# Chunk 0 of a fused attention and expert kernel: order of the weight pieces, place of the fifth weight sum, order of copies and joins in the pairs

**Profile.** The page is one execution under the profiler, slowest core; times in us unless marked ns, Lnnn a source line. Parts: engine busy times, 40 slices in busy tenths (PEclk is TensorE's granted clock), DMA queues, the critical chain, the costliest instruction groups (busy, mean ns, idle before and its releaser), DMA issues.

```text
span 1088.3 us, 20790 instructions
## 1 busy us (share of the span) xinstructions
PE 1033.8 (95%) x6574; PEld 917.9 (84%) x6575; DVE 723.7 (67%) x1570; ACT 578.3 (53%) x1238; POOL 352.3 (32%) x442
## 2 busy tenths in 40 slices
PE   7999999999489999999999999999899999999997
PEld 7999999877378888888898888788789998899996
DVE  7899999776468887887877887886853222622223
ACT  6888888654255665666566557556633222422112
POOL 6888888442621001000100100240342222322222
PEclk9999999999789999999999999999999999999999
DMA  6777788356644426344424543443354111311100
GB/s 201 203 215 203 223 247 264 128 154 232 195 174 170 150 98 213 107 145 166 155 98 146 173 133 111 138 137 118 120 204 126 39 40 42 115 49 52 53 19 21
DMA packets 108106, 151.69 MB, mean 139 GB/s; under 512 B 13694, under 2 KB 83710, under 8 KB 108032
## 3 DMA queue, kind: packets, MB, share of 16 engines
q1 hardware_dynamic: 99248, 127.61, 36.9%
q0 software_dynamic: 8512, 22.79, 5.9%
q10 hardware_dynamic: 272, 0.39, 0.1%
HBM read 123.29 MB, written 30.08 MB: 141 GB/s over the span
## 4 chain that ended last, share of the span: by engine, by line
PE 68%; DVE 10%; ACT 7%; issue 6%; POOL 4%; SPq 1%; DMA 1%; ACTq 0%; POOLq 0%; DVEq 0%
PE twin L2293 13%; PE twin L2356 12%; PE twin L2371 11%; PE twin L2249 7%; PE bank L2249 6%; PE bank L2123 6%; PE bank L2102 2%; PE twin L2090 2%; PE twin L2089 2%; PE bank L2130 2%; ACT g_hi L1181 1%; DVE h_sb L1673 1%; DVE g_sb L1627 1%; PE bank L2317 1%; PE bank L2293 1%
## 5 line engine op out<-in xcount | busy, mean ns | idle before, releaser
L2356 PE MATMUL twin<-xg_both,w_hi 128*128 128x256 f32 x768 | 140.2, 282 | 1.9 <-issue 0.9
L1949 DVE SCALAR_TENSOR_TENSOR g_lo<-twin,g_hi 128x256 fp32r<-128x256 f32 x96 | 40.7, 424 | 144.6 <-ACT g_hi L1286 144.4
L2356 PEld LDWEIGHTS twin<-xg_both,w_hi 128*128 128x128 f32 x768 | 121.9, 188 | 8.7 <-issue 2.3
L1286 ACT ACTIVATE g_hi<-twin 128x256 fp32r<-128x256 f32 x96 | 36.8, 384 | 160.5 <-PE twin L2356 160.3
L1627 DVE CUSTOM_DVE_ANT_0 g_sb<-y_sb,raw 128x512 f32<-128x512 f32 x160 | 117.0, 731 | 7.0 <-DMA raw<-w_gate_rows 2.7
L2293 PEld LDWEIGHTS twin<-raw_r,w_hi 128*128 128x128 f32 x480 | 81.5, 192 | 32.3 <-ACT h_sb L1191 10.7
L2293 PE MATMUL twin<-raw_r,w_hi 128*128 128x256 f32 x480 | 93.9, 288 | 14.2 <-ACT h_sb L1191 9.2
L2356 PE MATMUL twin<-xg_both,w_lo 128*128 128x256 f32 x384 | 107.2, 279 | 0.0
L2293 PEld LDWEIGHTS twin<-x_zone,w_hi 128*128 128x128 f32 x512 | 86.3, 188 | 19.2 <-DVE h_sb L1673 7.6
L2293 PE MATMUL twin<-x_zone,w_hi 128*128 128x256 f32 x512 | 97.7, 284 | 4.7 <-DVE h_sb L1673 4.0
L1176 ACT ACTIVATE turns<-turns 128x512 f32<-128x512 f32 x96 | 60.4, 630 | 61.3 <-DVE turns L1653 31.5
(11 more groups left out here) (290 smaller groups left out, 2864.7 us busy)
## 6 DMA issues: line engine op xcount, KB each, us to landing
w_hi<-sums_scratch SPq DMA_DIRECT2D x40, 512.0 KB, 3.9
w_lo<-sums_scratch SPq DMA_DIRECT2D x40, 512.0 KB, 5.3
raw<-w_expert SPq DMA_DIRECT2D x24, 512.0 KB, 4.5
raw_q<-q_twice SPq DMA_DIRECT2D x31, 384.0 KB, 3.8
raw<-w_dense SPq DMA_DIRECT2D x20, 512.0 KB, 5.9
raw<-w_gate_rows SPq DMA_DIRECT2D x40, 256.0 KB, 4.9
raw_k<-k_twice SPq DMA_DIRECT2D x16, 448.0 KB, 3.9
raw_k<-k_twice SPq DMA_DIRECT2D x16, 416.0 KB, 4.8
```

Source lines behind the costliest of these rows:

```text
L1286: act.activation(h_hi[f % 4], EH_BANK[f % 2][:, 0:TT], ACT.Relu).then_inc(h_hi_made, 1)
L1949: dve.scalar_tensor_tensor(out=h_lo[f % 4], in0=EH_BANK[f % 2][:, 0:TT], scalar=0.0, in1=h_hi[f % 4].bitcast(F32), op0=ALU.max, op1=ALU.su ...
L2356: last = pe.matmul(EH_BANK[f % 2][:, 0:TT], a[:, w], b[:, k, :, :], start=x == 0, stop=x == 3 * KD - 1)
```

**Timings so far.**

| | before |
|---|---|
| median of 3 runs | 1090.77 us (1089.83 to 1091.71) |
| the profiled execution | 1090.25 us, span 1088.3 us |
| PE busy | 1033.8 us, 95% |
| DVE busy | 723.7 us, 67% |
| ACT busy | 578.3 us, 53% |
| POOL busy | 352.3 us, 32% |
| chain that ended last | PE 68%, DVE 10%, ACT 7%, issue 6%, POOL 4%, SPq 1%, DMA 1% |

**Reference program.**

```python
x = attention(q, k, v)                # 4 x 8 heads, 768 positions, window 128, 4 sinks
x = x.transpose(0, 2, 1, 3).reshape(3072, 512)
h = x @ w_in                          # 512 x 2048
y = (h * np.cos(h)) @ w_out           # 2048 x 512
logits = y @ w_gate + modality_bias[modality_id]
e_idx = argmax(logits); gate_w = softmax(logits)[e_idx]
out[mask] = gate_w * (relu(y[mask] @ w1[e]) @ w2[e])   # 8 experts, F = 1024
```

**Modification.** Pieces 16 and 15 change places in the loading order, and the three small constant loads go behind pieces 18 and 19. Sums 0 to 3 are split one block later and, in ScalarE, between a block's turns and its cosine. The fifth sum is split straight into ring slot 0, which `load_sums(0)` filled from DRAM before. GpSimd joins each later sum before it stores the one ahead, and fills the list in DRAM after the sums. The x parts of chunk 1 are split in another order. In the pairs the last `copy_part` stands before `make_whole`, and the last `add_part` before the x parts; `QUOTA` is the same for all chunks.

```diff
--- before.py
+++ after.py
@@ -456,16 +456,28 @@
             return bank[6] if f in (2, FB1 - 1) else H_BANK[f % 2]
 
         SUMMED = (5, 7, 9, 11, 16, 17, 18, 19)
-        SUM_AT = {2: 0, 4: 1, 6: 2, 8: 3, 10: 4, 11: 5, 12: 6, 13: 7}
-        QUOTA = [(2 if c > 1 else 0, 2, 5, 5, 5, 5, 5, 3) if c < NCH - 2 else (2 if c == NCH - 2 else 0, 2, 6, 6, 6, 6, 6, 0)
-                 for c in range(1, NCH)]
-        LOGITS_BY = list(itertools.accumulate(q for row in QUOTA for q in row))
+        SUM_AT = {3: 0, 5: 1, 7: 2, 9: 3, 10: 4, 11: 5, 12: 6, 13: 7}
+        QUOTA = (0, 2, 6, 6, 6, 6, 6, 0)
+        LOGITS_BY = list(itertools.accumulate(QUOTA * (NCH - 1)))
 
         def raw_piece(n):
             return ORDER[n] if n < PIECES else n - PIECES
 
         def sums_of(j):
             return j + 4 if j < 4 else j - 4
+
+        def ring(w, s):
+
+            return w[:, 0:EP * PIECE].rearrange("p (j q n) -> p j q n", q=4, n=HALF)[:, 4 * s:4 * s + 4, 2, :]
+
+        def by_quarter(x):
+            return x.rearrange("p (q n) -> p q n", n=HALF)
+
+        def sums_place(m):
+
+            if m == 4:
+                return ring(w_hi, 0), ring(w_lo, 0)
+            return by_quarter(sum_hi[m % 2][:, :]), by_quarter(sum_lo[:, :] if m < 4 else raw_r[:, SUMMED[m] % 4, :])
 
         def wait_sums_stored(engine, m):
             engine.wait_ge(sum_stored[m % 2], 32 * (m // 2) + 32)
@@ -539,15 +551,16 @@
 
             def load_sums(N):
                 j, s = N % NP, N % 2
-                if N < 2:
-                    sp.wait_ge(hidden_done, FB1 // 2 * (N + 1))
+                if N == 1:
+                    sp.wait_ge(hidden_done, FB1)
                 else:
                     sp.wait_ge(product_done, PRODUCTS * (N - 2) + 5)
+                if N == 2:
+                    wait_sums_stored(sp, sums_of(0))
                 if N < NP:
                     wait_sums_stored(sp, sums_of(j))
                 for i, w in enumerate((w_hi, w_lo)):
-                    to = w[:, 0:EP * PIECE].rearrange("p (j q n) -> p j q n", q=4, n=HALF)[:, 4 * s:4 * s + 4, 2, :]
-                    sp.dma_start(to.bitcast(F32), sums_dram[j, i].rearrange("p (q n) -> p q n", n=HALF)).then_inc(ring_loaded[s], 16)
+                    sp.dma_start(ring(w, s).bitcast(F32), by_quarter(sums_dram[j, i])).then_inc(ring_loaded[s], 16)
 
             def load_gate_row(g):
                 at_least(sp, early_logits, CT * (g - 1))
@@ -650,15 +663,14 @@
 
 
             stage1_over(sp)
-            for j in range(8, PIECES):
+            for j in (8, 9, 10, 11, 12, 13, 14, 16, 15, 17):
                 load_dense(j)
             load_chunk(1)
+            for j in (18, 19):
+                load_dense(j)
             sp.dma_start(wg_sb[:, :, :], w_gate).then_inc(const_loaded, 16)
             sp.dma_start(mod_i[:, :, :], modality.bitcast(I32).rearrange("(t p) w -> p t w", p=P)).then_inc(const_loaded, 16)
             sp.dma_start(bias_sb[:, :, :].rearrange("p m e -> p (m e)"), modality_bias.partition_broadcast(P)).then_inc(const_loaded, 16)
-            for j in range(PIECES, PIECES + 4):
-                load_dense(j)
-            load_sums(0)
             load_sums(1)
             wait_sums_stored(sp, 7)
             row = 0
@@ -835,8 +847,8 @@
                 pool.wait_ge(sum_lo_made, m + 1)
                 n = SUMMED[m]
                 j = raw_piece(n)
-                pool.dma_start(sums_dram[j, 0], sum_hi[m % 2][:, :].bitcast(F32)).then_inc(sum_stored[m % 2], 16)
-                pool.dma_start(sums_dram[j, 1], sum_lo[:, :].bitcast(F32) if m < 4 else raw_r[:, n % 4, :].bitcast(F32)).then_inc(sum_stored[m % 2], 16)
+                for i, x in enumerate(sums_place(m)):
+                    pool.dma_start(by_quarter(sums_dram[j, i]), x.bitcast(F32)).then_inc(sum_stored[m % 2], 16)
 
             def add_rows(c):
 
@@ -859,16 +871,19 @@
             for m in range(4):
                 add_weights(m)
                 store_weights(m)
-            pool.wait_ge(dw_lo_made, 12)
+            add_weights(4)
+            add_weights(5)
+            store_weights(4)
+            add_weights(6)
+            store_weights(5)
+            add_weights(7)
+            store_weights(6)
+            add_rows(1)
+            store_weights(7)
             pool.memset(empty_list, 8192.0).then_inc(list_emptied, 1)
             pool.wait_ge(list_emptied, 2)
             for half in range(2):
                 pool.dma_start(list_dram[:, :].rearrange("(h p n) w -> h p (n w)", h=2, p=P)[half], empty_list).then_inc(list_filled, 16)
-            for m in range(4, 8):
-                add_weights(m)
-                if m == 5:
-                    add_rows(1)
-                store_weights(m)
             add_last_rows(1)
             for c in range(2, NCH):
                 add_rows(c)
@@ -1141,7 +1156,7 @@
                 act.wait_ge(sum_step, 4 * m + 4)
                 if m >= 2:
                     wait_sums_stored(act, m - 2)
-                act.activation(sum_hi[m % 2][:, :], raw[:, SUMMED[m] % 4, :], ACT.Copy).then_inc(sum_hi_made, 1)
+                act.activation(sums_place(m)[0], by_quarter(raw[:, SUMMED[m] % 4, :]), ACT.Copy).then_inc(sum_hi_made, 1)
 
             def upper_x(c, i):
 
@@ -1150,6 +1165,8 @@
                     act.wait_ge(x_sums_made, 4 * (c - 1) + (1, 2, 4, 6).index(i) + 1)
                 if c > 1:
                     act.wait_ge(product_done, PRODUCTS * (NP * (c - 1) - 1) + i + 1)
+                elif i == 0:
+                    act.wait_ge(sum_lo_made, 5)
                 elif i < 3:
                     wait_sums_stored(act, 4 + i)
                 else:
@@ -1192,11 +1209,16 @@
 
             def first_chunk():
                 for f in range(FB1):
+                    if f == FB1 - 1:
+                        upper_x(1, 1)
+                        upper_x(1, 2)
                     make_turns(f)
                     if f == 0:
                         act.activation(sine[:, :], cfg_lo[:, 0:1], ACT.Sin, scale=0.0)
-                    if f >= FB1 - 3:
-                        upper_x(1, f - FB1 + 3)
+                    if f in SUM_AT:
+                        upper_sums(SUM_AT[f])
+                    if f == FB1 - 2:
+                        upper_x(1, 0)
                     if f == FB1 - 1:
                         upper_x(1, 3)
                         break
@@ -1204,8 +1226,6 @@
                     upper_g(f)
                     if f > 0 and f + 4 < PIECES:
                         split_dense(f + 4)
-                    if f in SUM_AT:
-                        upper_sums(SUM_AT[f])
 
             def pair(N):
                 c, p = N // NP + 1, N % NP
@@ -1254,8 +1274,8 @@
                 if c == NCH - 1 and p == NP - 1:
                     exponentials_of(1)
                 make_turns(FB1 + 2 * N)
+                copy_part(N, 3)
                 make_whole(FB1 + 2 * N)
-                copy_part(N, 3)
 
             first_chunk()
             for N in range(PAIRED):
@@ -1633,8 +1653,8 @@
                 dve.wait_ge(sum_hi_made, m + 1)
                 if 0 < m < 4:
                     wait_sums_stored(dve, m - 1)
-                of = raw[:, SUMMED[m] % 4, :]
-                dve.tensor_tensor(sum_lo[:, :] if m < 4 else raw_r[:, SUMMED[m] % 4, :], of, sum_hi[m % 2][:, :].bitcast(F32), ALU.subtract).then_inc(sum_lo_made, 1)
+                hi, lo = sums_place(m)
+                dve.tensor_tensor(lo, by_quarter(raw[:, SUMMED[m] % 4, :]), hi.bitcast(F32), ALU.subtract).then_inc(sum_lo_made, 1)
 
             def lower_x(c, i):
                 dve.wait_ge(x_hi_made, x_count(c, i))
@@ -1674,14 +1694,16 @@
 
             def first_chunk():
                 for f in range(FB1):
+                    if f == FB1 - 1:
+                        lower_x(1, 1)
+                        lower_x(1, 2)
                     make_frac(f)
                     if f == FB1 - 1:
-                        lower_x(1, 2)
                         lower_x(1, 3)
                         break
                     make_g(f)
-                    if f >= FB1 - 3:
-                        lower_x(1, f - FB1 + 3)
+                    if f == FB1 - 2:
+                        lower_x(1, 0)
                     lower_g(f)
                     if f > 0 and f + 4 < PIECES:
                         split_dense(f + 4)
@@ -1692,7 +1714,7 @@
                 c, p = N // NP + 1, N % NP
                 a, b = (FB1 - 1, None) if N == 0 else (FB1 + 2 * N - 2, FB1 + 2 * N - 1)
                 ahead = p == NP - 1 and c + 1 < NCH
-                quota = QUOTA[c - 1][p]
+                quota = QUOTA[p]
                 last = c == NCH - 1
                 make_g(a)
                 if last and p == 2:
@@ -1727,21 +1749,21 @@
                 add_part(N, 1)
                 if p == 1:
                     copy_y(c - 1, 3)
+                if N == 0:
+                    lower_x(c, 6)
+                if b:
+                    lower_g(b)
+                add_part(N, 2)
```

(24 more changed lines are left out.)

**Forecast.** Where the change acts first, chunk 0's ring of engines and its waits for loads were the bound, not TensorE. With the pairs even, 1090.8 - 9 - 1 = 1080.8 us; predicted 1081 us, range 1073 to 1088.

**Effect.** Run time went down by 1.5%.

The changed kernel takes 1074.13 us (median of 4 runs, 1072.86 to 1075.82) against 1090.62 us before: a ratio of 0.9849, 95% interval 0.9832 to 0.9866, or 16.5 us less. The profiled execution has a span of 1072.4 us against 1088.3.

The account below looks back on a forecast made before the run.

Parts of the forecast that it names:

- 9 us gained by the end of chunk 0: Before pair 0: the new loading order, less the waits that return, leaves a gain of about 9 us.
- Those 16 us go, and do not all come back: Chunk 0, SyncE: the 11.52 us bias-load hold and 4.42 us for piece 16 vanish; part returns as other waiting.
- 9 us of new waits: End of chunk 0: 3 us each of waiting at the fifth sum, at piece 18 and around the row sums.
- six undisturbed blocks: Chunk 0 before pair 0: at 6.1 us a block, six would take 36.6 us where 54.97 stood.
- The fifth sum's block: Chunk 0: the fifth sum, wanted one block after the fourth, waits for GpSimd's joins, about 3 us.
- the waits for pieces 17 and 18: Chunk 0: the forecast named only piece 18, standing behind the 1 MB chunk load, 3 us more.
- the row sums: End of chunk 0: 3 us of waiting around them.
- The clock should recover 1 us: Chunk 0 before pair 0: TensorE's granted clock, at 0.7 to 0.8 there, should recover 1 us.
- I take the pairs as even: Pairs: the gain from ScalarE's copy and the loss from six logits taken to cancel, so no net change.
- The last copy: Pairs: ScalarE's copies hold TensorE 9.8 us in 13 waits; moving the last one up takes perhaps 3 us off.
- Up to 2.3 us lost in each of three chunks: Chunks 1 to 3: six logits in middle pairs instead of five lose up to 2.3 us each, partly returned at the last pair.

**Why the prediction was right, and where it was not.**

The main cause of the outcome is the order in which SyncE loads the weight pieces: with that order alone, on the kernel before, the time fell by 9.3 us (1090.10 to 1080.77), and with the old order put back into the changed kernel it rose by 12.5 us (to 1086.60). All other edits to chunk 0 bring its end 0.7 us forward with the new loading order, and with the old one it came 2.2 us later than before. The rest, some 6.5 us, comes from the orders of ScalarE and VectorE inside the pairs. Starting from the loads alone (1080.77), everything else but these two orders, the new QUOTA included, costs 5.3 us (1086.07); VectorE's order gives back 5.1 us (1081.02), and ScalarE's last copy moved up gives 6.9 us (1074.13).

- The forecast was 1081 us, range 1073 to 1088, with 9 us gained by the end of chunk 0. Measured: 1074.13 us, and 9.8 us at that place. Direction and range held; the forecast time was 7 us too long, near the lower end of its range.
- "Those 16 us go, and do not all come back", with 9 us of new waits. The six blocks before pair 0 now take 45.25 us, which is 8.7 us above six undisturbed blocks. That sum fits better than its parts. The fifth sum's block is 4.7 us over (10.78 against 6.1; 3 forecast), the next two, with the waits for pieces 17 and 18, are 1.9 and 1.0 us over (3 forecast), and the last two 0.8 and 0.5 us; the row sums (3 forecast) don't stand in the chain any more. That 8.7 came so near to 9 is partly luck. The mechanism, piece 16 out of the queue behind the small loads, was right but only half of it: with the small loads alone moved the kernel gained 4.1 us, as piece 16 then took 13.71 us to land behind the chunk load and beside the list fill. It had to be issued before the chunk load too. The Trainium skill ("Trainium Kernel Development and Optimization", Key Constraints) says that DMAs issued from the SP, ACT and POOL queues run on the same 16 DMA engines and interleave; this case agrees so far as the DMA share was 0.97 from 260 to 270 us before, with SyncE's chunk load and GpSimd's list fill under way. With the old loading order in the changed kernel, where the list fill came 50 us later, piece 16 landed 14.0 us after the issue of the chunk load, not 17.8.
- "The clock should recover 1 us": not seen in the changed kernel. The granted clock was 0.58 from 280 to 290 us before and is 1.00 there now, but TensorE's first products of pair 0 still run slowly (1.65 us for six against 1.62 before, 0.71 later on), and the clock from 300 to 310 us is 0.68. From the value for pair 0 to the pair's first fraction 14.3 us pass, where 13.3 did. Of this microsecond 0.7 is the last copy, which now stands ahead of the whole part that the fraction needs (13.6 us with it put back). With the loads alone the stretch took 12.5 us, so there some 0.8 us did come back; what in the other edits took it away is not shown.
- "I take the pairs as even" is the step that failed. They gave about 6 us. The last copy was priced at 3 us from the list of PE's waits (9.8 us in 13 waits), and moving it was worth 6.9. The list doesn't show the loss: from 310 to 750 us it gives 5.6 us for ScalarE's copies in the changed kernel and 5.4 us with the copy put back, while nearly every middle pair is 0.34 us longer (10.89 against 10.55, from the first fraction of one pair to that of the next). VectorE's order at the chunk's ends, the last join and the fraction ahead of x parts, was worth 5.1 us and had no term at all.
- "Up to 2.3 us lost in each of three chunks" for a sixth logit was read from chunk 4 of the kernel before, which had the old copy order. With both old orders that was about right: from pair 0's first fraction to the last pair's the traces show 441.8 us with the new QUOTA (756.55 - 314.77) and 436.7 with the old, in the kernel with the loads alone moved (749.60 - 312.88), so 5.1 us more, 1.5 to 1.9 us in each of three chunks. With the new orders the same stretch takes 429.5 us (743.57 - 314.03) and 426.1 (740.05 - 313.95), so 3.4 us, or 2.2 us of the measured time. The middle pairs stay at 10.55 us with six logits; the loss is mostly in the third pairs (11.90 us against 10.48).

**What to carry to other kernels.**

When a small load holds the issuing queue, look also at what stands between it and the load that is wanted: moving the small loads alone won 4 us, and issuing the wanted piece ahead of a 1 MB load as well won 9. In a software pipeline put the operation that frees a buffer for the bottleneck engine ahead of one whose result that engine wants later, and judge it by the length of a period (10.55 against 10.89 us), since a loss of 0.34 us in nearly every period did not raise the sum in the list of waits here. Effects of two edits on one ring need not add: price a term in the order that the changed kernel has (here the new quota of logits cost 5.1 us with the old orders and 3.4 with the new).

**What the runs showed of the hardware.**

An 8 KB load can hold the queue that issues it for long. Before the change the bias load took SyncE 11.52 us behind the chunk load, with 3072 runs of 8 bytes (the modality load) before it and the list fill beside it. It took 7.62 us in the same place without the list fill. Behind the last pieces it took 5.06 us in the changed kernel, and 2.65 and 2.67 us where only loads were moved in the kernel before. Why the issue waits was not tried apart: the small runs ahead of it were in every kernel.

VectorE's splits get longer while GpSimd is adding. The timeline of VectorE in the kernel before with the new loading order alone:

```profile
257.22 1.23 DVE L1504 TENSOR_TENSOR w_lo<-raw,w_hi 128x1024 fp32r<-128x1024 f32 x1 [0.25 <-ACT w_hi L1002]
...
263.68 2.58 DVE L1504 TENSOR_TENSOR w_lo<-raw,w_hi 128x1024 fp32r<-128x1024 f32 x1 [0.26 <-ACT w_hi L1002]
```

The same split took 1.23 us, and 2.58 us while GpSimd joined a piece. The Trainium skill ("SBUF — State Buffer", SBUF: two separate sides) says that a VectorE operation with two SBUF inputs and a GpSimd operation that reads SBUF take one shared port pair as an exclusive lock, for a whole instruction. The trace agrees that the two take turns: the split is 1.35 us longer, about as much as GpSimd's first two joins beside it (0.75 and 0.73 us), and the next join, which starts 1.0 us before the split ends, takes 1.61 us. Which of the two came first can't be read from it, with starts only 0.05 us apart. So a gain from an earlier piece is partly paid back when GpSimd's joins move onto VectorE's splits.
